# Strassen-style second feed-forward layer: output stores in two lots of three, and the second step's weight sums made during the first layer

## The edit

The six stores of a pair of tiles were issued in one go between the output weights of step d + 1 and the input weights of step d + 2, with d = 8 or 16. Now tile 1's three are issued after both loads of the iteration d = 9 or 17, and tile 0's three after both loads of d = 10 or 18; the last pair's six stand behind the loop. The sums of the weights of twin 1 are made (DVE) and rounded (ACT) in step 92 of the first layer, no longer in twin 0. In twin 0, DVE makes the two activation sums of the next pair of tiles at the end of the step rather than at its beginning. POOL's work and PE's are as before.

```diff
+A_APART = 4
...
             for d in range(1, TWINS + 1):
                 if d + 1 < TWINS:
                     load_a(d + 1)
                     load_o(d + 1)
-                if d >= TWIN_SLABS and d % TWIN_SLABS == 0:
-                    for tile in range(2):
-                        for g in range(GROUPS):
-                            store(d // TWIN_SLABS - 1, tile, g)
+                if d > TWIN_SLABS and d % TWIN_SLABS in (1, 2):
+                    for g in range(GROUPS):
+                        store(d // TWIN_SLABS - 1, 2 - d % TWIN_SLABS, g)
+            for tile in range(2):
+                for g in range(GROUPS):
+                    store(TWIN_TILES - 1, tile, g)
...  VectorE
-                if s == A_FROM:
-                    a_sums(0)
+                if s >= A_FROM and (s - A_FROM) % A_APART == 0 and (s - A_FROM) // A_APART < 2:
+                    a_sums((s - A_FROM) // A_APART)
...
             for d in range(TWINS):
                 if d > 0:
                     low_block(d - 1, 3)
-                for tick in ticks_in(d):
-                    b_tick(*tick)
+                if d > 0:
+                    for tick in ticks_in(d):
+                        b_tick(*tick)
                 sum_up(d, H_C11)
...
-                if d + 1 < TWINS:
+                if 0 < d < TWINS - 1:
                     a_sums(d + 1)
...
                 low_block(d, 2)
+                if d == 0:
+                    for tick in ticks_in(d):
+                        b_tick(*tick)
...  ScalarE
-                if s == A_FROM:
-                    a_plain_hi(0)
-                    a_sums_hi(0)
+                if s >= A_FROM and (s - A_FROM) % A_APART == 0 and (s - A_FROM) // A_APART < 2:
+                    a_plain_hi((s - A_FROM) // A_APART)
+                    a_sums_hi((s - A_FROM) // A_APART)
...
-                if d + 1 < TWINS:
+                if 0 < d < TWINS - 1:
                     a_plain_hi(d + 1)
-                if d + 1 < TWINS:
                     a_sums_hi(d + 1)
```

## What the kernel has to compute

```python
def reference(q, k, v, tau, moe..., moe2...):     # cut
    scores = scale * q @ k.T                      # 4 batches, 8 heads, 576 x 64
    attn = softmax of the scores within tau of the row's maximum
    x = (attn @ v) as 2304 tokens x 512
    r = np.maximum(x @ w_in, 0.0)                 # first layer, 512 -> 2048 -> 512
    x = (s * (r * r) + b) @ w_out
    h = x @ w2_in                                 # second layer, 512 -> 2048 -> 512
    return (h * (1.0 / (1.0 + np.exp(-1.702 * h)))) @ w2_out
```

## The kernel as it stood

| what | value |
|---|---|
| median of 3 runs | 1021.88 us (1020.71 to 1023.87) |
| profiled execution, its own time | 1022.94 us |
| profiled execution, its span | 1021.1 us |
| PE busy | 989.9 us (97%) |
| DVE busy | 801.5 us (78%) |
| POOL busy | 657.9 us (64%) |
| ACT busy | 605.1 us (59%) |
| chain that ended last, PE's share | 82% |

### Its profile

How to read it: one execution, slowest core, us unless ns; L and a number is a source line. 1 busy time by engine, 2 the same in 40 slices (tenths; PEclk the granted TensorE clock), 3 DMA queues, 4 the chain that set the end, 5 groups by cost and what they waited for, 6 DMA issues and landing times.

```text
span 1021.1 us, 18040 instructions
## 1 busy us (share of the span) xinstructions
PE 989.9 (97%) x5832; PEld 890.1 (87%) x5832; DVE 801.5 (78%) x1755; ACT 605.1 (59%) x1112; POOL 657.9 (64%) x714
## 2 busy tenths in 40 slices
PE   5978999999999999999999999999999999999998
PEld 4867888888888888888899999898988989889897
DVE  5999999999999999999646766877667777556563
ACT  5876665666676667665545755654546545454453
POOL 5758997778888788887657775444544544445442
PEclk9999999999999999999999999999999999999999
DMA  6228777688877887768733540112123121231212
GB/s 194 89 77 228 219 203 221 173 242 226 211 208 186 236 209 214 206 177 215 205 122 125 184 148 32 39 66 83 42 83 123 63 83 43 82 132 55 83 47 78
DMA packets 101420, 144.26 MB, mean 141 GB/s; under 512 B 10704, under 2 KB 72784, under 8 KB 101328
## 3 DMA queue, kind: packets, MB, share of 16 engines
q1 hardware_dynamic: 101328, 143.11, 48.5%
HBM read 102.96 MB, written 4.72 MB: 105 GB/s over the span
## 4 chain that ended last, share of the span: by engine, by line
PE 82%; DVE 12%; issue 2%; DMA 2%; ACT 1%; POOL 1%; SPq 0%; DVEq 0%; ACTq 0%; POOLq 0%
PE shared L810 12%; PE y_ps L829 11%; PE y_ps L927 9%; PE shared L903 9%; PE scores L927 9%; PE scores L729 7%; PE scores L903 7%; PE scores L786 6%; PE scores L810 5%; PE y_ps L849 4%; DVE scores L1010 4%; DVE prob L1036 3%; DVE blocks L1050 2%; PE scores L849 1%; DMA a_raw<-twin_in 1%
## 5 line engine op out<-in xcount | busy, mean ns | idle before, releaser
L1229 ACT ACTIVATE prob<-scores,neg_max 128x576 f32<-128x576 f32 (+1 forms) x160 | 118.9, 743 | 132.2 <-DVE scores L1010 130.0
L1568 POOL TENSOR_TENSOR a_sum_lo<-a_sum,a_hi 128x256 fp32r<-128x256 f32 x96 | 70.0, 740 | 187.4 <-DVE scores L1132 124.6
L1517 POOL TENSOR_TENSOR w_lo<-w_raw,win_hi 128x512 fp32r<-128x512 f32 x96 | 129.0, 1344 | 23.0 <-ACT win_hi L1267 18.7
L1010 DVE TENSOR_SCALAR_CACHE_REDUCE scores<-scores,consts 128x576 f32<-128x576 f32 (+1 forms) x160 | 129.3, 808 | 16.3 <-PE scores L729 14.8
L1524 POOL TENSOR_TENSOR w_lo<-w_raw,wout_hi 128x512 fp32r<-128x512 f32 x96 | 125.7, 1310 | 23.2 <-ACT wout_hi L1274 23.2
L1511 POOL TENSOR_SCALAR prob<-prob,row_inv 128x576 f32<-128x576 f32 (+1 forms) x160 | 126.1, 800 | 12.0 <-DVE row_inv L1024 11.7
L1036 DVE SCALAR_TENSOR_TENSOR prob<-scores,limit,prob 128x576 f32<-128x576 f32 (+1 forms) x160 | 128.3, 809 | 0.8 <-DVE limit L1017 0.5
L810 PE MATMUL shared<-act_hi,win_hi 128*128 128x384 f32 x280 | 95.3, 340 | 5.4 <-DVE gate L1066 3.4
L1050 DVE STREAM_TRANSPOSE blocks<-prob 128x576 f32<-128x576 f32 (+1 forms) x136 | 97.2, 752 | 3.1 <-DMA prob_t<-blocks 2.8
L810 PE MATMUL shared<-act_hi,w_lo 128*128 128x384 f32 x280 | 95.0, 339 | 0.0
L810 PE MATMUL shared<-act_lo,win_hi 128*128 128x384 f32 x280 | 94.5, 338 | 0.0
(11 more groups left out here) (154 smaller groups left out, 2934.3 us busy)
## 6 DMA issues: line engine op xcount, KB each, us to landing
w_raw<-slabs SPq DMA_DIRECT2D x93, 512.0 KB, 4.2
a_raw<-twin_in SPq DMA_DIRECT2D x24, 512.0 KB, 4.6
o_raw<-twin_out SPq DMA_DIRECT2D x24, 512.0 KB, 3.6
prob_t<-blocks SPq DMA_DIRECT2D x96, 120.0 KB, 2.8
k_raw<-k SPq DMA_DIRECT2D x32, 288.0 KB, 4.5
prob_t<-blocks SPq DMA_DIRECT2D x96, 96.0 KB, 2.8
v_sb<-v SPq DMA_DIRECT2D x26, 320.0 KB, 4.3
q_raw<-q SPq DMA_DIRECT2D x40, 192.0 KB, 4.5
```

The costliest lines, as they stand in the source:

```text
L1010: nc.vector.tensor_scalar(place, place, scale_c[0:m, :], None, ALU.mult, ALU.min, accum_out=neg_max[0:m, j % STATS:j % STATS + 1]).then_in ...
L1229: nc.scalar.activation(prob[0:m, j % PROBS, :].rearrange("p (a n) -> p a n", a=2), scores[j % 2][0:m, :, 0:HALF], ACT.Exp, bias=neg_max[0: ...
L1517: nc.gpsimd.tensor_tensor(in_of(w_lo, n), in_of(w_raw, n), win_hi[n % IN_HI][:].bitcast(F32), ALU.subtract).then_inc(win_lo_ready, 1)
```

## A guess before measuring

PE was taken to bound the second layer, every gap there lengthening the kernel. The sum was 1021.88 - 3.3 (changes of pair) - 0.9 (first step) = 1017.7 us, between 1016.3 and 1019.9.

## On the chip

New time over old: 0.9943, so faster.

| what | before | after |
|---|---|---|
| median of 6 runs each | 1022.31 us (1020.71 to 1023.87) | 1016.22 us (1015.79 to 1017.41) |
| ratio, 95% interval | | 0.9943 [0.9932, 0.9953] |
| profiled execution, its own time | 1022.94 us | 1017.41 us |
| profiled execution, its span | 1021.1 us | 1015.6 us |

The kernel is faster by 0.57%, which is 5.8 us by the ratio (4.8 to 7.0 by its interval). The prediction was 1017.7 us, between 1016.3 and 1019.9, with a gain of 4.2 us: the direction was right, the gain too small, and the median lies 0.08 us under the range.

The account below looks back on a forecast made before the run.

Parts of the forecast that it names:

- The stores: At the two changes of pair six stores delay the input weights' load; moving them gains 2 x 1.63 = 3.3 us.
- Half a lot is free: Three stores behind both loads delay the next load about 2.1 us; 1.81 us is free, PE's slack covers 0.3 us.
- strongest way to end not faster: Four loads each cost 0.8 us, backlog moves into second step: about 1021.5 us; chance 0.22 for within 0.3%.
- The first step of the second layer: DVE's backlog of activation and weight sums leaves PE idle 0.89 of 10 us; moving both gains about 0.9 us.
- The cost of the moved activation sums: In the second layer's second step, activation sums now fall ahead of its first sum, which may cost 0.3 us.

## Looking back

### Why the prediction was right about the direction and too small in one term

The main cause of the measured outcome is the place of the stores in SyncE's issue queue. Before, six stores stood ahead of the load of the next input weights at each of the two changes of pair. They held the queue for 4.1 us, the load went out that much later, VectorE waited 2.3 us for the weights and TensorE stood still behind it, for 0.40 and 0.77 us in the profile: the step took 17.34 us instead of 15.71, and 17.31 at the second change. With three stores ahead of a load both steps take 15.71 us, and the 3.23 us are 64% of the 5.06 us that the two traces give to the change. The other 1.83 us come from the first two steps of the second layer, where work of VectorE that was not urgent stood ahead of sums and gates that TensorE waited for.

**The stores: 3.3 us forecast, 3.23 us measured.** The term was read from the distance of two issues that mark a step's end, compared with an ordinary step. With the stores moved alone the kernel took 1018.19 us against 1022.0 (ratio 0.9965, interval 0.9953 to 0.9976), and both steps were back at 15.7 us. Timeline of PE, kernel before, in the step behind the six stores:

```profile
782.93 0.41 PE L903 MATMUL scores<-b_hi_last,a_hi 128*128 128x384 f32 x1 [0.40 <-DVE kept L1132]
...
784.99 0.41 PE L903 MATMUL shared<-b_hi,a_hi 128*128 128x384 f32 x1 [0.77 <-DVE gate L1139]
```

The mechanism held against two rivals. With all six stores still in that step but behind the load, the step also took 15.71 us, so their traffic costs nothing when the load is ahead of them. In the kernel before, the load that was held up by 4.15 us was read 5.2 us after its issue (775.56 to 780.76), where the median load lands after 4.6 us: so a slower landing accounts for an estimated 0.6 us of the lateness, the queue for the rest. With all six in one lot a step later, copies long done, they held the queue for 4.90 us and the step took 17.90 us, so it was not their wait for copies.

**Half a lot is free: forecast as just covered, and it was just covered, with some luck.** The prediction took 2.1 us as the delay by three stores and 1.81 us of it as free. In the changed kernel, at the first change of pair, the input weights were issued 1.86 and 2.92 us after the output weights, where 0.37 us is usual, so the delay was 1.49 and 2.55 us; VectorE waited 0.39 us behind the second lot (0.19 us at the second change), and no step grew. With the stores moved alone VectorE waited 0.51 us after a delay of 2.11 us, which cost nothing, and 0.87 us after a delay of only 1.51 us, and that step took 15.91 us. So the free part of the delay is not a fixed 1.81 us: by the same subtraction it was 2.16 us in the changed kernel (2.55 less 0.39) and 1.60 and 0.64 us with the stores moved alone, because the loads took different times to land. TensorE's slack covered a wait of 0.51 us but not one of 0.87, so the 0.3 us of the forecast were within it. The forecast's "strongest way to end not faster", that four loads would each cost 0.8 us, did not come true, but the 0.2 us lost in that one step shows that this mechanism exists.

**The first step of the second layer: 0.9 us forecast, 1.83 us measured. This is the step that failed.** The prediction sized it by "PE is idle for 0.89 of 10 us". Two things were wrong with that. The window left out the gap before 640 us; and the busy time of a pipelined matmul reaches over the start of the next one, so it hides part of each gap. Timeline of PE, kernel before, in the order of the three gaps:

```profile
635.81 0.34 PE L849 MATMUL y_ps<-g_hi,w_lo 128*128 128x384 f32 x1
636.34 0.41 PE L903 MATMUL scores<-b_hi,a_hi 128*128 128x384 f32 x1 [0.19 <-DVE gate L1139]
636.59 0.34 PE L903 MATMUL scores<-b_sum_lo,a_hi 128*128 128x384 f32 x1
...
641.07 0.34 PE L903 MATMUL scores<-b_hi,a_lo 128*128 128x384 f32 x1
642.15 0.41 PE L903 MATMUL shared<-b_hi,a_hi 128*128 128x384 f32 x1 [0.75 <-DVE gate L1139]
...
644.66 0.34 PE L849 MATMUL y_ps<-g_hi,w_lo 128*128 128x384 f32 x1
645.14 0.41 PE L903 MATMUL shared<-b_hi,a_hi 128*128 128x384 f32 x1
645.39 0.34 PE L903 MATMUL shared<-act_hi,a_hi 128*128 128x384 f32 x1
```

Matmuls start every 0.17 us when nothing holds them. From start to start the three gaps are 0.53, 1.08 and 0.48 us, so they lose 0.36, 0.91 and 0.31 us; and the matmul behind each gap starts its successor 0.25 us later, not 0.17 (636.34 to 636.59), which is 0.08 us more each time. That is 1.58 + 0.24 = 1.82 us, and 1.83 were gained. That they agree to 0.01 us is partly chance: a fourth, smaller irregularity at 640.10 us (0.12 us in all) went as well, and the second step took 0.05 us more. The third gap shows no wait at all in brackets. By busy time the same three gaps lost only 0.19 + 0.75 + 0.14 = 1.08 us. The Trainium skill, Perfetto Trace Analysis (Identifying the Most-Contended Engine), says that a matmul's busy share is no good measure of how near TensorE is to its limit, since matmuls are pipelined. This case's trace agrees, with 1.08 us by busy time against 1.82 us by starts; here it is because a record (0.33 us) is longer than the distance between two starts (0.17 us). The prediction did it right for the stores, by the distance of two marks, and wrong here, by a busy share.

**Which sums were in the way.** With the weight sums moved alone the first two steps gained 1.44 us, with the activation sums moved alone 0.52 us, and both together 1.83. The second and third gaps thus went with the weight sums, which stood directly before the sums and the gate that the sixth and seventh products wait for; the first gap went with the activation sums, which stood before the first sum of the step. The division is not clean: the activation sums, moved alone, also shortened the second gap by 0.19 us (1.08 to 0.89 us between starts), so a delay of VectorE is carried on to later waits, less than in full.

**The cost of the moved activation sums: 0.3 us forecast, at most 0.05 us measured in the whole change.** The forecast's reason, that they now fall ahead of the second step's first sum, is real: moved alone they made the second step 0.25 us longer. In the whole change the weight sums are gone too, VectorE comes to them earlier (644.01 us, against 645.36 when moved alone). From the start of the second step's first output product to the start of its fourth TensorE took 12.61 us (643.93 to 656.54) against 12.56 us before (646.26 to 658.82).

**What stays open.** The medians differ by 6.09 us and the ratio gives 5.8 us, the traces 5.06 us. The interval (4.8 to 7.0 us) holds the latter. The profiled execution of the changed kernel was the slowest of its six (1017.41 us, the others 1015.79 to 1016.29), and the first load of the second layer's weights, ahead of which no kernel here was changed, came at 577.8 to 578.0 us in four of the seven profiles and at 579.5 to 579.9 in the other three, before and after among them. So most of the rest is likely to be the spread of the attention part between executions. That wasn't tested.

### What to carry to other kernels

A queue that issues in program order charges a transfer nobody waits for to the load behind it: put the load first and the stores behind it, or cut the lot until what stands ahead of a load fits into the load's slack. Size a gap of a pipelined engine by the distance of marks or of instruction starts against an undisturbed repetition, not by busy time in a window. Where a stage begins with a backlog, move away first the work that stands right ahead of the awaited instruction (1.44 of 1.83 us here), and check that it has slack where it lands.

### What the runs showed of the hardware

- Issues of stores add up in SyncE's queue. Six stores of 256 KB held it for 4.11 us (0.69 us each), and for up to 5.22 us in another placement, while three took between 1.42 and 2.48 us. The Trainium skill, DMA: Bandwidth & Descriptors (Issuing engines are not separate DMA queues), says that issuing from several engines saves only the issue time, usually small beside the transfer. For a single store this case's trace agrees: the median issue took 0.43 us and the median landing 4.4 us in the kernel before. But the load behind six of them pays all six issues, 4.11 us, nearly as much as the 4.6 us that the median load takes from its issue to its landing. Stores issued from another engine were not tried.
- A load of the same size behind three stores can land at different speeds: issued at 803.09 us in the changed kernel, its first reader ran at 807.99 (4.9 us); issued at 802.27 us with the stores moved alone, at 808.68 (6.4 us). So the slack of such a load should not be counted on to the last 1.5 us.
